# V of eight batches computed in one stage, kept in DRAM and split batch by batch

## The edit

V of all eight batches is computed in 32 rounds among the blocks of `s1`, four rounds a block. A round takes four batches' states at once: they are split into hi and lo, and 12 matmuls on tiles of 64 rows by 128 columns with 256 moving columns (the block's split weights, which `s1` uses too) write a pair of banks. ScalarE empties one bank and VectorE the other into one of four staging buffers, and a DMA of 512 KB stores it in DRAM. `s1` now has one pair of banks instead of two, and the rounds have three. For each batch, two DMAs of 1 MB load V back into one of two buffers, and ScalarE and VectorE split it block by block in the loop, one batch ahead. The units and the order of the loop that belonged to them go: TensorE alternates layer 1 and layer 2 strictly. Several semaphores that count steps of VectorE are merged into one each (not shown). In the second network VectorE makes the low half of the first tile ahead of a polynomial in the step p = 1.

```diff
+    def tensor_round(self, pe, n, bank, split, w12):
+        f, r, half = n // 4, n // 2 % 2, n % 2
+        pe.wait_ge(self.s_lo, r + 1)
+        after(pe, self.v_act, self.before(n))
+        after(pe, self.v_dve, self.before(n))
+        to = bank[2 * self.pair(n):2 * self.pair(n) + 2]
+        for k in range(2):
+            q = 2 * half + k
+            for m, (s, t) in enumerate(PASSES):
+                for g in range(G):
+                    rows = slice(g * D, (g + 1) * D)
+                    mm = pe.matmul(to[g][:, k * 2 * P:(k + 1) * 2 * P], split[t][rows, r, q, :, :].rearrange("p b n -> p (b n)"),
+                                   w12[s][f % WRING][rows, q, :, :].rearrange("p a c -> p (a c)"), start=m == 0, stop=m == LAST)
+        mm.then_inc(self.v_done, 1)
+    def scalar_empty(self, act, n, bank):
+        act.wait_ge(self.v_done, n + 1)
+        after(act, self.v_out[n % VRING], 16 * (n // VRING))
+        act.activation(self.stage[n % VRING][:, :, 0, :], bank[2 * self.pair(n)].rearrange("p (k c) -> p k c", k=2), ACT.Copy
+                       ).then_inc(self.v_act, 1)
+    def store(self, sp, n):
+        f, r, half = n // 4, n // 2 % 2, n % 2
+        sp.wait_ge(self.v_act, n + 1)
+        sp.wait_ge(self.v_dve, n + 1)
+        sp.dma_start(self.dram[r, :, 2 * half:2 * half + 2, f, :], self.stage[n % VRING][:, :, :, :].rearrange("p k g c -> p k (g c)")
+                     ).then_inc(self.v_out[n % VRING], 16)
+    def load(self, sp, b, half):
+        for n in range(VRING):
+            sp.wait_ge(self.v_out[n], 16 * NV // VRING // (2 if b == half == 0 else 1))
+        after(sp, self.v_lo, NF1 * (b - 1))
...
+            sp.dma_start(self.raw[b % 2][q * NS:(q + 1) * NS, 4 * half:4 * half + 4, :],
+                         self.dram[b // 4, b % 4 * NS:(b % 4 + 1) * NS, q, 4 * half:4 * half + 4, :]).then_inc(self.v_first if b == half == 0 else self.v_in[b % 2], 16)
+    def scalar_split(self, act, b, f):
...
+        act.activation(self.vsp[0][:, f, :, :, :], self.raw[b % 2][:, f, :].rearrange("p (g a c) -> p a g c", g=G, a=2), ACT.Copy
+                       ).then_inc(self.v_hi, 1)
+    def vector_split(self, dve, b, f):
+        dve.wait_ge(self.v_hi, NF1 * b + f + 1)
+        dve.tensor_tensor(self.vsp[1][:, f, :, :, :], self.raw[b % 2][:, f, :].rearrange("p (g a c) -> p a g c", g=G, a=2),
+                          plain(self.vsp[0][:, f, :, :, :]), ALU.subtract).then_inc(self.v_lo, 1)
...
         def s1(f):
-            after(pe, s1_pm, f - 1)
+            after(pe, s1_pm, f)
...
-        values.tensor_unit(pe, 0, 0, pv)
+        pe.wait_ge(w_lo, 1)
+        values.tensor_round(pe, 0, bank, states, w12)
+        pe.wait_ge(prod_lo, NF1)
+        values.tensor_round(pe, 1, bank, states, w12)
         sread_turn(B - 1)
-        pe.wait_ge(prod_lo, NF1)
-        values.tensor_unit(pe, 0, 1, pz)
-        for f in range(NF1):
+        for n in range(2, 4):
+            values.tensor_round(pe, n, bank, states, w12)
+        s1(0)
+        for f in range(1, NF1):
+            pe.wait_ge(w_lo, f + 1)
+            for n in range(4 * f, 4 * f + 4):
+                values.tensor_round(pe, n, bank, states, w12)
             s1(f)
...
         def entry(b, k, last=False):
...
-            unit(b, 2)
-            unit(b, 3)
-            pairs(b, 1, k, last)
...
+            for f in range(1, NF1):
+                layer1(b, f, k, last)
+                layer2(pe, b, f - 1)
...
             if p == 1:
                 add_c12(n)
+                low1(n - 1)
                 poly2(n - 1)
-                low1(n - 1)
```

More of the change, by code:

```diff
@@ L61 @@
 GRING = 3
+VRING = 4
+NV = 4 * NF1
 USES = [(0, f) for f in range(NF2)] + [(1, f) for f in range(NF2)]
@@ L89, in __init__ @@
         self.sT = small("sT", [P, B, Q, NS])
-        self.w_raw = nc.alloc_sbuf_tensor_at("w_raw", [P, Q, 2, F1], F32, offset=w_at + Q * 2 * F1 * 4)
+        raw_at = w_at + Q * 2 * F1 * 4
+        self.w_raw = nc.alloc_sbuf_tensor_at("w_raw", [P, Q, 2, F1], F32, offset=raw_at)
         size = NF1 * 2 * G * P * 4
+        self.raw = [nc.alloc_sbuf_tensor_at(f"v_raw{n}", [P, NF1, G * 2 * P], F32, offset=raw_at + n * size) for n in range(2)]
         self.vsp = [nc.alloc_sbuf_tensor_at(f"vsp_{n}", [P, NF1, 2, G, P], F32R, offset=vsp_at + s * size) for s, n in enumerate(("hi", "lo"))]
+        self.stage = [nc.alloc_sbuf_tensor_at(f"v_stage{n}", [P, 2, G, 2 * P], F32, offset=vsp_at + size // 2 + n // 2 * size + n % 2 * size // 4)
+                      for n in range(VRING)]
@@ L93, in __init__ @@
+        self.dram = nc.dram_tensor("v_dram", [B // 4, P, Q, NF1, G * 2 * P], F32, kind="Internal").ap()
         self.w_in = [sem(f"w_in{n}") for n in range(2)]
[L94 to L100, removed]
-        for q in range(Q):
[L102 to L122, removed]
+        self.s_hi, self.s_lo = sem("s_hi"), sem("s_lo")
@@ new lines, in __init__, with pair, before, scalar_states @@
+        self.v_done, self.v_act, self.v_dve = sem("v_done"), sem("v_act"), sem("v_dve")
+        self.v_out = [sem(f"v_out{n}") for n in range(VRING)]
+        self.v_in, self.v_first = [sem(f"v_in{n}") for n in range(2)], sem("v_first")
+        self.v_hi, self.v_lo = sem("v_hi"), sem("v_lo")
+    def pair(self, n):
+        return (1, 0, 1, 0)[n] if n < 4 else (n - 2) % 3
+    def before(self, n):
+        return max((k + 1 for k in range(n) if self.pair(k) == self.pair(n)), default=0)
+    def scalar_states(self, act, split):
+        for r in range(B // 4):
+            act.activation(split[0][:, r, :, :, :], self.sT[:, 4 * r:4 * r + 4, :, :].rearrange("p b q n -> p q b n"), ACT.Copy
+                           ).then_inc(self.s_hi, 1)
@@ new lines, in vector_states @@
+    def vector_states(self, dve, split):
+        for r in range(B // 4):
+            dve.wait_ge(self.s_hi, r + 1)
+            dve.tensor_tensor(split[1][:, r, :, :, :], self.sT[:, 4 * r:4 * r + 4, :, :].rearrange("p b q n -> p q b n"),
+                              plain(split[0][:, r, :, :, :]), ALU.subtract).then_inc(self.s_lo, 1)
+    def tensor_round(self, pe, n, bank, split, w12):
[12 more added lines that the diff above has]
+        mm.then_inc(self.v_done, 1)
@@ new lines, in scalar_empty, with vector_empty @@
+    def scalar_empty(self, act, n, bank):
[3 more added lines that the diff above has]
+                       ).then_inc(self.v_act, 1)
+    def vector_empty(self, dve, n, bank):
+        dve.wait_ge(self.v_done, n + 1)
+        after(dve, self.v_out[n % VRING], 16 * (n // VRING))
+        dve.tensor_copy(self.stage[n % VRING][:, :, 1, :], bank[2 * self.pair(n) + 1].rearrange("p (k c) -> p k c", k=2)
+                        ).then_inc(self.v_dve, 1)
@@ new lines, in scalar_split @@
+    def scalar_split(self, act, b, f):
+        if b == 0 and f < 4:
+            act.wait_ge(self.v_first, 16 * Q)
+        else:
+            act.wait_ge(self.v_in[b % 2], 16 * Q * (2 * (b // 2 + 1) - (b % 2 == 0)))
+        act.activation(self.vsp[0][:, f, :, :, :], self.raw[b % 2][:, f, :].rearrange("p (g a c) -> p a g c", g=G, a=2), ACT.Copy
[4 more added lines that the diff above has]
+                          plain(self.vsp[0][:, f, :, :, :]), ALU.subtract).then_inc(self.v_lo, 1)
@@ L125 @@
+TURNED, ROW_MAX, ROW_SUB, ROW_SUM, ROW_GUARD, ROW_INV, SCALED = range(1, 8)
+ROW_STEPS = SCALED
 class Rows:
@@ L130, in __init__ @@
         self.rmax, self.rsum, self.rinv = (small(n, [P, J * H]) for n in ("rmax", "rsum", "rinv"))
-        self.turned, self.row_max, self.row_sub, self.row_exp = (sem(n) for n in ("rows_turned", "row_max", "row_sub", "row_exp"))
-        self.row_sum, self.row_guard, self.row_inv, self.scaled, self.aT_out = (
-            sem(n) for n in ("row_sum", "row_guard", "row_inv", "rows_scaled", "aT_out"))
+        self.rows_dve, self.row_exp, self.aT_out = sem("rows_dve"), sem("row_exp"), sem("aT_out")
     def room(self, e):
@@ L141, in vector_turn @@
         after(dve, self.aT_out, e)
-        dve.transpose(self.room(e).rearrange("p (g t) n -> p g (t n)", g=G), self.aT[:, :, e, :]).then_inc(self.turned, 1)
+        dve.transpose(self.room(e).rearrange("p (g t) n -> p g (t n)", g=G), self.aT[:, :, e, :]).then_inc(self.rows_dve, 1)
     def vector_max(self, dve, e):
-        dve.wait_ge(self.turned, e + 1)
-        dve.tensor_reduce(self.rmax[:, :], self.room(e), AX.X, ALU.max).then_inc(self.row_max, 1)
+        dve.wait_ge(self.rows_dve, ROW_STEPS * e + TURNED)
+        dve.tensor_reduce(self.rmax[:, :], self.room(e), AX.X, ALU.max).then_inc(self.rows_dve, 1)
     def vector_sub(self, dve, e):
-        dve.wait_ge(self.row_max, e + 1)
+        dve.wait_ge(self.rows_dve, ROW_STEPS * e + ROW_MAX)
         a = self.room(e)
-        dve.tensor_tensor(a, a, self.rmax[:, :].unsqueeze(2).to_broadcast([P, J * H, NS]), ALU.subtract).then_inc(self.row_sub, 1)
+        dve.tensor_tensor(a, a, self.rmax[:, :].unsqueeze(2).to_broadcast([P, J * H, NS]), ALU.subtract).then_inc(self.rows_dve, 1)
```

(169 more changed lines are left out.)

## The program it belongs to

```python
# x (8, 8, 512, 64), state (8, 8, 32, 64): batches, heads, rows, width
a = softmax(scale * x @ state^T);   xread = a @ state        # 512 token rows a batch
a2 = softmax(scale * state @ x^T);  sread = a2 @ x           # 32 state rows a batch
x = concat([xread, sread])          # (4608, 512): heads side by side
h = ((x @ w1) * (x @ w2)) @ w3      # first network, d_ff 1024
x = h @ w_out
h = x @ w_in; x = (h - tanh(h)) @ w_out2   # second network, d_ff 2048
```

## The kernel as it stood

| what | value |
|---|---|
| median time of 3 runs | 1200.66 us (1200.57 to 1200.68) |
| profiled execution, its own time | 1200.46 us |
| span of that execution's profile | 1198.6 us |
| TensorE matmul busy | 1191.6 us (99%) |
| TensorE weight load busy | 967.7 us (81%) |
| VectorE busy | 835.1 us (70%) |
| ScalarE busy | 620.4 us (52%) |
| HBM traffic | 187.70 MB read, 42.99 MB written |
| chain that ended last | TensorE 98%, VectorE 1%, DMA 1% |

### One profiled run, no edit

One profiled execution on the slowest core, in us unless ns is written; L12 is line 12 of the kernel. 1 busy time (PEld: TensorE's weight loads), 2 busy tenths in 40 slices (PEclk: granted clock), 3 DMA queues, 4 the chain that ended last, 5 costly groups with the idle time before them and its releaser, 6 DMA issues.

```text
span 1198.6 us, 16636 instructions
## 1 busy us (share of the span) xinstructions
PE 1191.6 (99%) x6436; PEld 967.7 (81%) x6436; DVE 835.1 (70%) x970; ACT 620.4 (52%) x861; POOL 0.7 (0%) x7
## 2 busy tenths in 40 slices
PE   9999999999999999999999999999999999999998
PEld 6789777777777777888888888888888888888887
DVE  5656656666666555698893798883988938889643
ACT  6664443444444334566662666644666536666331
POOL 0000000000000000000000000000000000000000
PEclk9999999999999999999999999999999999999999
DMA  9931423233233137375575655594655757555794
GB/s 374 404 154 39 146 98 140 97 114 115 93 127 132 63 129 293 113 265 193 193 250 215 226 213 193 179 348 139 241 194 193 278 184 253 200 192 198 265 330 160
DMA packets 54462, 231.77 MB, mean 193 GB/s; under 512 B 5104, under 2 KB 6640, under 8 KB 50416
## 3 DMA queue, kind: packets, MB, share of 16 engines
q1 hardware_dynamic: 53632, 229.79, 52.4%
q10 hardware_dynamic: 752, 0.92, 0.3%
HBM read 187.70 MB, written 42.99 MB: 192 GB/s over the span
## 4 chain that ended last, share of the span: by engine, by line
PE 98%; DVE 1%; DMA 1%; issue 0%; SPq 0%; ACT 0%; DVEq 0%
PE bank L352 25%; PE wide L2035 22%; PE wide L1318 15%; PE bank L2035 7%; PE wide L1345 7%; PE bank L1345 7%; PE bank L930 3%; PE wide L958 2%; PE wide L2128 2%; PE wide L2142 2%; PE bank L104 1%; PE wide L104 1%; PE wide L1033 1%; PE wide L908 1%; PE wide L888 1%; PE wide L896 1%
## 5 line engine op out<-in xcount | busy, mean ns | idle before, releaser
L352 PE MATMUL bank<-yc_hi,wi 128*128 128x512 f32 x896 | 293.9, 389 | 0.0
L2035 PE MATMUL wide<-wz,gsp 128*128 128x512 f32 x1152 | 286.8, 389 | 1.3 <-DVE gsp L1850 1.3
L2035 PEld LDWEIGHTS wide<-wz,gsp 128*128 128x128 f32 x1152 | 215.9, 188 | 47.7 <-DVE gsp L1850 3.0
L352 PEld LDWEIGHTS bank<-yc_hi,wi 128*128 128x128 f32 x896 | 168.2, 188 | 35.2
L352 PE MATMUL bank<-yc_lo,wi 128*128 128x512 f32 x448 | 174.3, 389 | 0.0
L1318 PE MATMUL wide<-psp_hi,w_hi 128*128 128x512 f32 x256 | 101.3, 396 | 0.0
L1318 PE MATMUL wide<-psp_lo,w_hi 128*128 128x512 f32 x256 | 99.8, 390 | 0.0
L1318 PE MATMUL wide<-psp_hi,w_lo 128*128 128x512 f32 x256 | 99.6, 389 | 0.0
L352 PEld LDWEIGHTS bank<-yc_lo,wi 128*128 128x128 f32 x448 | 84.1, 188 | 17.2
L2035 PE MATMUL bank<-wz,gsp 128*128 128x512 f32 x384 | 95.0, 390 | 0.0
L1580 ACT ACTIVATE q<-h 128x1024 f32<-128x1024 f32 x32 | 34.0, 1062 | 98.7 <-issue 79.6
(11 more groups left out here) (159 smaller groups left out, 2167.7 us busy)
## 6 DMA issues: line engine op xcount, KB each, us to landing
wz<-wz_parts SPq DMA_DIRECT2D x128, 512.0 KB, 5.8
wi<-wi_parts SPq DMA_DIRECT2D x32, 1792.0 KB, 8.3
wi_parts<-part_sp SPq DMA_DIRECT2D x16, 1024.0 KB, 4.8
xT<-in_x_cols SPq DMA_DIRECT2D x8, 1024.0 KB, 8.8
xs<-in_x_rows SPq DMA_DIRECT2D x8, 1024.0 KB, 8.2
wz_parts<-zpart_sp SPq DMA_DIRECT2D x16, 512.0 KB, 2.9
y_dram<-ysb SPq DMA_DIRECT2D x8, 1024.0 KB, 3.9
st_wi<-wi_parts SPq DMA_DIRECT2D x8, 1024.0 KB, 5.5
```

What stands on the lines that cost most here:

```text
L352: mm = pe.matmul(to, wi[:, s, op - 1, k, :], (self.y_hi, self.y_lo)[t][:, at, k, :], start=start and k + m == 0, stop=k == 1 and m == LAST ...
L2035: mm = pe.matmul(to, gsp[slot][:, s, f % 2, j * P:(j + 1) * P], second.wz[m % WZ][:, u, :], start=f + m2 == 0, stop=f == NF2 - 1 and m2 == ...
```

## Forecast, written ahead of the run

TensorE was taken to bound the kernel wherever the change acts: -32 (old V units) + 26 (matmuls) + 2 (bubbles) + 2 (ring) + 1 (stalls) - 1 (reordering) = -2 us; with some ring wait hidden, 1197.5 us, range 1188 to 1213.

## Measured

Change in run time: +1.1%.

The changed kernel takes 1213.75 us (1212.26 to 1214.76), beside 1200.67 us for the kernel before in the same series: ratio 1.0108, 95% interval 1.0096 to 1.0121. It is slower by 13.1 us; the forecast was 1197.5 us. The profiled execution's span went from 1198.6 to 1211.2 us, 12.6 us, so the trace holds nearly all of it.

The account below looks back on a forecast made before the run.

Parts of the forecast that it names:

- 1 us of stalls in all: Batch loop: crowded VectorE steps were to stall TensorE by 1 us in total, with VectorE still under TensorE's time.
- The sizing behind it: Batch loop, VectorE: eight 1024-wide splits in place of eight 512-wide ones were to add about 5 us a batch.
- 30 for the rounds: State rows' first layer: time added by the 32 rounds, made of 26 us matmuls, 2 us bubbles, 2 us ring wait.
- 2 for the two units there: Before the state rows' second layer: one pair of old V units removed, priced near 2.0 us of TensorE.
- The matmuls themselves: State rows' first layer: 32 rounds of 12 matmuls, 23 us if the 64-row halves overlap fully, counted as 26.
- 2 us for bubbles: State rows' first layer: TensorE gaps around the shared banks, 2 us added.
- 2 us for the ring: Rounds' stores, 16.8 MB at 340 GB/s, close to the DMA limit: 2 us of waiting on the four-slot ring.
- The strongest other way: Rounds: the 64-row halves do not overlap, 46 us of matmuls, about 1215 us; no own chance, any slower result 0.30.
- the forecast's own sum: Whole kernel: -32 + 26 + 2 + 2 + 1 - 1 = -2 us, then 1197.5 us since some ring wait hides.
- 2.0 us a pair: Old V units on TensorE: each of sixteen pairs holds it near 2.0 us, so removal saves 32 us.
- the 1 us forecast for the second network's reordering: Second network: moving its low split ahead of a polynomial was to save about 1 us.
- the -3 forecast: Whole kernel: net change behind the forecast of 1197.5 us; the terms summed to -2, with some ring wait hidden.

## Afterwards

### Why the prediction was wrong

**The main cause.** The changed kernel is slower because of the order of one DMA queue. The loads of V for batch 2 stand ahead of the store of the first split piece of the second network's weights. They may start only when batch 0's V is split, near 159 us, and the queue's engine works in order, so the store, whose data were ready at about 150 us, is issued at 162.7 and lands 8.8 us later, behind 2 MB of loads. The wait for its turn, over 12 us, is the larger part: with the store issued first it still took 7.4 us to land, and TensorE did not stop. ScalarE, which must reuse that buffer for the next piece, stands 12.9 us with the token rows' products queued behind it; TensorE stands 8.4 us and runs the next 12 matmuls in 4.9 instead of 2.7 us. Batch 1 repeats it with 2.1 and 1.9 us. Together 14.6 us. With the store alone moved ahead of the loads the kernel took 1198.8 instead of 1213.8 us, and with the store between the halves of the loads 1206.1 us.

**The step that failed.** The forecast gave the batch loop "1 us of stalls in all", from VectorE's load. It asked whether each engine had room for the new work, and not which old transfer the new loads would hold up in the queue that they share. The term of 1 us was 14.6 us. The sizing behind it was off too: the new splits were taken as 1024 wide, but they are 512 wide like the old ones, 64 of each, so VectorE's work in the loop did not grow. Its busy time rose from 835.1 to 856.8 us by the emptying of the rounds' banks, 32 times 0.69 us.

**The rounds: the sum right, its parts not.** The way to the state rows' second layer grew by 28.6 us; the forecast had 30 for the rounds less 2 for the two units there, so 28. The matmuls themselves were dearer in the forecast than on the chip (26 against 23 us: a round of 12 takes 0.72 us), and the 2 us for bubbles and 2 us for the ring stood against more than that. Eight staging buffers instead of four brought the second layer forward by 3.4 us, and TensorE stood 1.1 us ahead of the first round, behind the split of the states. The rest is the changes between the rounds' tiles of 64 rows and full tiles, which the forecast did not price: at each of 17 such changes two matmuls start 0.2 instead of 0.12 us after the one before. That is about 0.2 us a change and 3.2 us in all, an estimate from the starts that no run tested alone. The sum 23.0 + 3.4 + 1.1 + 3.2 - 2 is 28.7 us. Two matmuls on 64 rows start in each 0.12 us (first two rows); the other rows show one change of tiles.

```profile
79.67 0.28 PE L138 MATMUL bank<-w_hi,s_hi 64*128 64x256 f32 x2
79.79 0.28 PE L138 MATMUL bank<-w_hi,s_lo 64*128 64x256 f32 x2
...
82.16 0.28 PE L138 MATMUL bank<-w_lo,s_hi 64*128 64x256 f32 x2
82.37 0.39 PE L1038 MATMUL wide<-srs_hi,w_hi 128*128 128x256 f32 x1
82.59 0.28 PE L1038 MATMUL wide<-srs_hi,w_lo 128*128 128x256 f32 x1
```

**The strongest other way named the time, not the reason.** It said about 1215 us if the two 64-row halves did not overlap. They overlap fully, as these rows show; that the time came out near its figure is chance. The figure does not follow from the forecast's own sum either: 46 in place of 26 us would have given 1217 to 1219 us. The Trainium skill's page "TensorEngine Tiling (Array Packing)", section Available Configurations, lists 64 by 128 as a configuration of two tiles; the trace agrees, with two such matmuls in each 0.12 us.

**What was taken away.** The old V units were priced at 2.0 us a pair; with the store moved ahead of the loads the loop runs 31.5 us shorter than before, for fifteen pairs, 2.1 us each. From the loop's end to the end of the kernel the time fell by 0.5 us, beside the 1 us forecast for the second network's reordering; the 1.3 us that TensorE had waited there for a low split are gone, but waits of 0.7 us for another step of VectorE are new there.

**A small term left out.** The state rows' second layer took 1.3 us more after a stop of 3.1 us before it, at a mean granted clock of 0.85, between the two levels (2.4 GHz is 1.0, 1.2 GHz is 0.5).

So with the store ahead of the loads the change is worth about -2 us (1198.8 against 1200.9), near the -3 forecast.

### What to carry to other kernels

When a change adds transfers to a queue that works in order, list what stands behind each of them there, when its own wait ends, and which engine waits for the transfer behind it: a load with a late condition belongs behind every store that is ready earlier. Look for it in the chain of waits as a DMA on the path whose data were ready long before its issue (150 against 162.7 us here). A landing far above the usual time (8.8 us against a median of 2.9) points the same way but proves nothing: 7.4 us cost nothing once the store was issued early. And after an engine is freed of one wait, price the next one before counting the gain: eight staging buffers instead of four gave 5.0 us and the loop took 3.8 back.

### What the runs showed of the hardware

The median store of a piece of the second network's weights (512 KB) landed 2.9 us after its issue. With 1 MB of loads of V issued just ahead of it in the same queue such a store took 6.6 and 7.5 us, and with 2 MB 8.8 and 9.6 us; with the store moved ahead of the loads it still took 7.4 us, while 2 MB of loads issued some 8 us earlier were landing until 155.6 us. Ahead of the first stop the last of the eight loads landed at 170.4 us and the store behind them at 171.5. The Trainium skill's page "DMA: Bandwidth & Descriptors", section Queues, rings and completion order, says that each DMA engine consumes descriptors in ring order; these landings agree.

Short stops cost more than their length: after TensorE stood 8.4 us, 12 matmuls took 4.9 us at a mean granted clock of 0.58, between the levels of 1.2 and 2.4 GHz; after 4.2 and 2.1 us they still took 4.4 and 4.6 us, against 2.72 at the full clock. The state rows' second layer began at a mean granted clock of 0.85 after a stop of 3.1 us, and at 1.00 in the run with eight staging buffers, with no stop ahead of it.

A change of tile shape on TensorE shows in the starts: in the changed kernel, between the rounds' matmuls on 64 rows and those on 128 rows, two starts came 0.21 and 0.22 us after the one before instead of 0.12, in either direction.
